# Which engine makes the low parts of the weights, when new weights are taken over, and where one drain stands, in a gated scan with two feed-forward layers

**Profile.** How to read it: one execution, slowest core, us unless ns; L and a number is a source line. 1 busy time by engine, 2 the same in 40 slices (tenths; PEclk the granted TensorE clock), 3 DMA queues, 4 the chain that set the end, 5 groups by cost and what they waited for, 6 DMA issues and landing times.

```text
span 2007.9 us, 28460 instructions
## 1 busy us (share of the span) xinstructions
PE 1975.6 (98%) x8699; PEld 1626.0 (81%) x8700; DVE 1614.2 (80%) x2463; ACT 1264.3 (63%) x2217; POOL 108.5 (5%) x102
## 2 busy tenths in 40 slices
PE   8899999999999999999999999999999999999999
PEld 5678888888888888888779888888888888888887
DVE  7888888888888888888887787787777877778776
ACT  6677777877777777777665554554555545555454
POOL 5500000000000000000530000000000000000000
PEclk9999999999999999999999999999999999999999
DMA  3210101101001011011110110100101101011000
GB/s 115 69 40 22 64 32 31 52 14 59 32 30 52 30 44 42 21 63 44 42 58 1 40 43 1 42 15 27 42 0 42 42 0 42 0 42 42 0 21 21
DMA packets 38215, 71.13 MB, mean 35 GB/s; under 512 B 3360, under 2 KB 5920, under 8 KB 38176
## 3 DMA queue, kind: packets, MB, share of 16 engines
q1 hardware_dynamic: 38176, 70.66, 10.4%
HBM read 45.75 MB, written 24.90 MB: 35 GB/s over the span
## 4 chain that ended last, share of the span: by engine, by line
PE 84%; DVE 8%; ACT 3%; issue 2%; POOL 1%; DMA 1%; SPq 0%; DVEq 0%; ACTq 0%
PE y_ps L297 15%; PE y_ps L298 15%; PE y_ps L299 15%; PE x_ps L289 7%; PE x_ps L288 7%; PE x_ps L287 7%; PE q_ps L288 4%; PE q_ps L287 4%; PE q_ps L289 4%; DVE full L758 3%; PE p_ps L287 2%; PE p_ps L289 2%; PE p_ps L288 2%; ACT full L532 2%; DVE g_lo L775 2%
## 5 line engine op out<-in xcount | busy, mean ns | idle before, releaser
L539 ACT CAST g_hi<-full 128x512 fp32r<-128x512 f32 (+1 forms) x768 | 472.7, 616 | 272.7 <-DVE full L758 137.6
L775 DVE TENSOR_TENSOR g_lo<-full,g_hi 128x512 fp32r<-128x512 f32 (+1 forms) x768 | 513.1, 689 | 141.9 <-ACT g_hi L539 136.8
L297 PE MATMUL y_ps<-g_hi,wo_hi 128*128 128x512 f32 (+1 forms) x1536 | 598.5, 390 | 15.5 <-DVE g_lo L775 9.6
L299 PE MATMUL y_ps<-g_hi,wo_lo 128*128 128x512 f32 (+1 forms) x1536 | 595.5, 388 | 0.0
L298 PE MATMUL y_ps<-g_lo,wo_hi 128*128 128x512 f32 (+1 forms) x1536 | 595.5, 388 | 0.0
L504 ACT COPY part<-x_ps 128x512 f32<-128x512 f32 (+1 forms) x576 | 331.5, 576 | 239.6 <-PE x_ps L289 234.2
L297 PEld LDWEIGHTS y_ps<-g_hi,wo_hi 128*128 128x128 f32 x1536 | 288.7, 188 | 84.1 <-DVE g_lo L775 15.5
L299 PEld LDWEIGHTS y_ps<-g_hi,wo_lo 128*128 128x128 f32 x1536 | 288.7, 188 | 57.2
L298 PEld LDWEIGHTS y_ps<-g_lo,wo_hi 128*128 128x128 f32 x1536 | 288.8, 188 | 56.5
L287 PE MATMUL x_ps<-x_hi,wi_hi 128*128 128x512 f32 (+1 forms) x768 | 299.1, 389 | 5.4 <-DVE x_lo L725 3.7
L288 PE MATMUL x_ps<-x_lo,wi_hi 128*128 128x512 f32 (+1 forms) x768 | 297.7, 388 | 0.0
(11 more groups left out here) (55 smaller groups left out, 1731.1 us busy)
## 6 DMA issues: line engine op xcount, KB each, us to landing
gate<-f_logit SPq DMA_DIRECT2D x44, 256.0 KB, 2.7
drive<-x SPq DMA_DIRECT2D x44, 256.0 KB, 2.9
y<-y_out SPq DMA_DIRECT2D x22, 512.0 KB, 2.8
raw<-y SPq DMA_DIRECT2D x22, 512.0 KB, 4.3
out<-y_out SPq DMA_DIRECT2D x21, 512.0 KB, 2.8
wi_stage<-w_in SPq DMA_DIRECT2D x16, 256.0 KB, 3.7
wo_stage<-w_out SPq DMA_DIRECT2D x16, 256.0 KB, 3.0
y_out<-f_logit SPq DMA_DIRECT2D x4, 224.0 KB, 3.8
```

What stands on the lines that cost most here:

```text
L297: nc.tensor.matmul(bank, hi, g_hi[:, g % 2, c, :W], start=start, stop=False, skip_group_check=True)
L299: return nc.tensor.matmul(bank, lo, g_hi[:, g % 2, c, :W], start=False, stop=stop, skip_group_check=True)
L539: nc.scalar.copy(g_hi[:, g % 2, c, :W], full[:, c, :W]).then_inc(g_hi_ready, 1)
L775: nc.vector.tensor_tensor(g_lo[:, par, c, :W], full[:, c, :W], g_hi[:, par, c, :W].bitcast(F32), ALU.subtract).then_inc(g_split, 1)
```

**Starting point.**

- median of three runs: 2009.64 us
- the profiled execution's own time: 2009.86 us
- its span, first to last instruction: 2007.9 us
- TensorE busy: 1975.6 us (98%)
- VectorE busy: 1614.2 us (80%)
- ScalarE busy: 1264.3 us (63%)
- GpSimd busy: 108.5 us (5%)
- mean granted TensorE clock: 0.998

**Computes.**

```python
sig = 1 / (1 + exp(-f_logit))
f = lower_bound + (1 - lower_bound) * sig;  i = 1 - f
for t in range(S):                      # the scan
    h = f[:, t] * h + i[:, t] * x[:, t];  y[:, t] = h
x = y.reshape(B * S, D)
h = x @ w_in;  x = (h - tanh(h)) @ w_out              # layer 1
h = x @ w_in2; out = maximum(0.01 * h, h) @ w_out2    # layer 2
```

**Change tried.** The low parts of all weights are made by VectorE instead of GpSimd: `wi_split` stands after `make_g(C11)` and `wo_split` after `make_g(C21)` of a slot, the two first splits between the x preparations at the start. GpSimd keeps the sums; they wait for `wi_ready` now. Layer 2's pairs are taken in 14 slots, from slot 1 of tile 11 to slot 6 of tile 12, by two tables. The third drain moves from the start of slot 1 to slot 0, between `round_g(C22)` and `round_g(C21)`. SyncE's loads are put in an order that fits.

```diff
+    WI_SLOT = (1, 3, 5, 7, 8, 10, 11, 13)
+    WO_SLOT = (2, 4, 6, 8, 9, 11, 12, 14)
+    def taken_over(s, g, slots):
+        if not isinstance(s, int) or s not in (LAST, SWITCH):
+            return None
+        at = 8 * (s - LAST) + g
+        return slots.index(at) if at in slots else None
@@ sync
-            for n in range(10, 16):
+            for n in (10, 11, 12):
                 load_wi(n)
                 load_wo(n)
+            load_wi(13)
             store(LAST, 1, 0)
             store(LAST, 1, 1)
+            sp.wait_ge(y_stored, 32 * LAST)
+            load_raw(SWITCH + 1)
+            load_wo(13)
+            for n in (14, 15):
+                load_wi(n)
+                load_wo(n)
             sp.wait_ge(y_stored, 32 * TILES)
-            load_raw(SWITCH + 1)
             load_raw(SWITCH + 2)
@@ scalar, slot
-                if g == 1 and not first:
-                    drain(s - 1, 1, 0)
...
-                if isinstance(s, int) and s == LAST and g >= 1:
-                    wi_round(GROUPS + g - 1)
-                if isinstance(s, int) and s == SWITCH and g == 0:
-                    wi_round(2 * GROUPS - 1)
+                j = taken_over(s, g, WI_SLOT)
+                if j is not None:
+                    wi_round(GROUPS + j)
... (wo_round in the same way)
                 round_g(s, g, C22, W)
+                if g == 0 and not first:
+                    drain(s - 1, 1, 0)
                 round_g(s, g, C21, W)
@@ vector
+            def first_wi_split_raw(): ...    # 384 columns, after x_split(0, X11, 0)
+            def first_wi_split_sums(): ...   # 512 columns, after x_split(0, T2, 1)
+            def wi_split(n):
+                g = n % GROUPS
+                dve.wait_ge(wi_hi_ready, n + 1)
+                nc.vector.tensor_tensor(
+                    wi_lo[:, g, :, :], wi_stage[:, n % 2, 1:8, :], wi_hi[:, g, :, :].bitcast(F32), ALU.subtract
+                ).then_inc(wi_ready, 1)
... (wo_split likewise, 512 columns)
                 make_g(q, par, C11, W, layer)
+                if first and g + 1 < GROUPS:
+                    wi_split(g + 1)
+                j = taken_over(s, g, WI_SLOT)
+                if j is not None:
+                    wi_split(GROUPS + j)
                 add_c22(q, par, W)
...
                 make_g(q, par, C21, W, layer)
+                if first:
+                    wo_split(g)
+                j = taken_over(s, g, WO_SLOT)
+                if j is not None:
+                    wo_split(GROUPS + j)
                 add_c12(q, par, W)
@@ gpsimd (all splits go)
             def sum_weights(n):
                 st = wi_stage[:, n % 2, :, :]
+                if n >= 2:
+                    pool.wait_ge(wi_ready, n - 1)
                 pool.wait_ge(wi_in[n % 2], 16 * (n // 2 + 1))
```

More of the change, by code:

```diff
@@ L598, in slot @@
                     wo_round(g)
[L599 to L602, removed]
+                j = taken_over(s, g, WO_SLOT)
+                if j is not None:
+                    wo_round(GROUPS + j)
                 if g == 7 and preps:
@@ L777, in split_g, with first_wi_split_raw, first_wi_split_sums, wo_split @@
                 ).then_inc(g_split, 1)
+            def first_wi_split_raw():
+                dve.wait_ge(first_wi_hi_ready, 1)
+                nc.vector.tensor_tensor(
+                    wi_lo[:, 0, W22:S1, :], wi_stage[:, 0, 1:4, :], wi_hi[:, 0, W22:S1, :].bitcast(F32), ALU.subtract
+                ).then_inc(first_wi_ready, 1)
+            def first_wi_split_sums():
+                dve.wait_ge(wi_hi_ready, 1)
+                nc.vector.tensor_tensor(
+                    wi_lo[:, 0, S1:, :], wi_stage[:, 0, 4:8, :], wi_hi[:, 0, S1:, :].bitcast(F32), ALU.subtract
+                ).then_inc(wi_ready, 1)
+            def wi_split(n):
+                g = n % GROUPS
+                dve.wait_ge(wi_hi_ready, n + 1)
+                nc.vector.tensor_tensor(
+                    wi_lo[:, g, :, :], wi_stage[:, n % 2, 1:8, :], wi_hi[:, g, :, :].bitcast(F32), ALU.subtract
+                ).then_inc(wi_ready, 1)
+            def wo_split(n):
+                g = n % GROUPS
+                dve.wait_ge(wo_hi_ready, n + 1)
+                nc.vector.tensor_tensor(
+                    wo_lo[:, g, :, :, :].rearrange("p f k n -> p (f k n)"), wo_stage[:, n % 2, :],
+                    wo_hi[:, g, :, :, :].rearrange("p f k n -> p (f k n)").bitcast(F32), ALU.subtract,
+                ).then_inc(wo_ready, 1)
             def slot(s, g, layer, prev, scans, preps):
@@ L836, in _ @@
             x_split(0, X11, 0)
+            first_wi_split_raw()
             sums13(0, 1)
@@ L840, in _ @@
             x_split(0, T2, 1)
+            first_wi_split_sums()
             scan(0, 3)
@@ L876, in sum_weights @@
                 nc.gpsimd.tensor_tensor(st[:, 7, :], st[:, 3, :], st[:, 5, :], ALU.subtract).then_inc(sums_w_ready, 1)
[L878 to L901, removed]
             def slot(s, g):
@@ L906, in slot @@
                         sum_weights(g + 2)
[L907 to L920, removed]
+                j = taken_over(s, g, WI_SLOT)
+                if j is not None:
+                    sum_weights(GROUPS + j)
             def tile(s):
@@ L927, in _ @@
             sum_weights(0)
-            first_wi_split()
             sum_weights(1)
```

**Outcome.** Faster: a run takes 0.79% less time than it did.

The changed kernel takes **1993.39 us** (median of 4 runs, 1992.62 to 1993.72), the kernel before beside it 2009.2 (4 runs): **0.9921 of the time, 95% interval 0.9908 to 0.9934**. Forecast were 1989.0 with 1980 to 2001. The profiled execution took 1993.17, its span 1991.2, at a granted TensorE clock of 0.998 as before. By the two profiled executions 16.7 us are won, by the medians 15.8; forecast were 20.6.

A forecast was written before the change was run, and what follows sets the result against it. TensorE holds 84% of the chain, so time is won only where it stands still; in tile 0 VectorE's loop decides. Tile 0 -6.9, start -1.0, drains -3.5, tile 11 -8.35, tile 12 -0.85: -20.6, forecast 1989, range 1980 to 2001.

The forecast's parts named there:

- Rival 3: VectorE pays GpSimd's split prices, 2.13 and 1.22 us; tile 0 +7, whole kernel +5.5 us slower, 2015; chance 0.04.
- rival 1: TensorE becomes the bound everywhere, tile 0 gives -16.6, whole kernel -34 us, 1976; chance 0.12.
- rival 4: Load order doesn't hold: weight pairs 14 and 15 late, two groups lose 5 us each, 1999; chance 0.20 with rival 2.
- Rival 2: GpSimd's sums block VectorE's layer-1 chain in full, 1.8 us a group; sum -9, 2001; chance 0.20 with rival 4.
- groups 5 to 7 ... 9.9 + 9.6 + 9.7: Tile 0's last three windows, without scans, take 29.2 us for 32.91, -3.7.
- 0.35 for each of ten tiles: Third drain moved to slot 0: of 0.5 us lost at each layer-1 boundary 0.35 is won, -3.5 in all.
- The start: Up to 34.10 us, VectorE's instructions shorten by about 1.7 us, added splits take some back: -1.0.
- groups 1 to 4: Tile 0's scan groups: VectorE's loop decides at 11.4 us each, four windows 48.78 to 45.6, -3.2.
- Tiles 11 and 12: Layer 2's weight splits fit except in tile 11's group 7: 82.4 for 90.75 (-8.35) and 75.4 for 76.25 (-0.85).

The follow-up runs named there:

- sums_cut: The changed kernel with each of GpSimd's four weight sums cut from 128 columns to 1: 1988.46 us, ratio 0.9888 to the kernel before.
- spread_only: The changed kernel, but GpSimd makes all splits as before, in the change's 14 slots and with its drain: 2002.85 us, ratio 0.997 to the kernel before.
- no_barrier: The changed kernel without TensorE's waits for all wo_lo ahead of tiles 1 and 13: 1993.06 us, ratio 0.9922 to the kernel before.
- wo_gap: in_gap with tile 0's wo_lo moved between full and g_lo of C12, its weights rounded a group earlier: 1989.03 us, ratio 0.9894 to the kernel before.
- drain_only: The kernel before with the third drain alone moved to slot 0 of the next tile: 2007.79 us, ratio 0.9992 to the kernel before.
- drain_back: The changed kernel with the third drain back at the start of slot 1: 1994.71 us, ratio 0.9929 to the kernel before.
- copy_first: in_gap with ScalarE's chain copy ahead of the gate in group 1 of every layer-1 tile: 1993.88 us, ratio 0.9915 to the kernel before.
- bend_first: wi_slots with ScalarE's bend of C21 (layer 2: leak) between first and second drain in every tile's slot 0: 1986.13 us, ratio 0.988 to the kernel before.
- in_gap: no_barrier with tile 0's wi_lo put between g_lo of C12 and drive, its weights rounded earlier: 1990.31 us, ratio 0.9899 to the kernel before.
- wi_cut: The changed kernel with VectorE's low parts of w_in after the first cut from 896 to 2 columns: 1989.07 us, ratio 0.9891 to the kernel before.
- wi_slots: wo_gap with layer 2's fourth wi pair taken in slot 4 instead of 7: 1987.9 us, ratio 0.989 to the kernel before.

**Why the prediction was right, and where it wasn't.**

**Right, with its mechanism:** the time is inside the range, 4 us over the forecast. VectorE takes the splits at its own price (1.086 and 0.681 us), its loop stays the limit of the scan groups in tile 0 (11.83 for the 11.5 predicted), tile 11 loses all but 1.1 us of its excess, the weights come in time, layer 2 doesn't move. Rival 3 is refuted by the price, rival 1 by the windows over 11 in tile 0 (groups 2 to 4), rival 4 by tile 12, where TensorE waits for no weight. Rival 2, the sums' full block, would have made the loop 12.9; sums_cut measured 0.6 us a group for its 1.8. (Four windows of 12.9 would be 2.8 us over the 48.78 of before, not the 3.1 of that rival's sum; it changes nothing.)

The Trainium skill, SBUF — State Buffer, section Who interferes with whom, was weighed in the prediction for the sums. The runs agree with its exclusive lock where the GpSimd instruction is long (2.19 us for a 0.69 instruction, spread_only, group 7). Four short sums a group cost VectorE's loop a third of the worst case (sums_cut).

**The step that failed** is "groups 5 to 7 ... 9.9 + 9.6 + 9.7". The windows are 10.29, 9.69 and 11.09, and 1.4 of the 1.9 us missing are in the last. VectorE's work was counted by length, not by when its last piece is wanted: wo_lo of group 7 is made late in the slot, and two products wait for it, the y product (0.88 in no_barrier) and, through the barrier ahead of tile 1, the first x product of the next tile (1.47 in the changed kernel). In the kernel before GpSimd made this split beside VectorE, and the barrier stood there too without having been looked at. no_barrier shortens the last window by 0.6 (0.3 to 0.6 net of tile 1); wo_gap, with the splits moved into VectorE's waits as well, shortens the three windows by 2.0 (31.08 to 29.04).

**Mis-sized, the drain:** "0.35 for each of ten tiles" was 0.16 for a typical one, 1.5 in all where 3.5 was predicted (drain_only, drain_back); the 0.4 that the table's 1.9 has over that stands in tile 1. The place was right; the return was not. The wait moves on to the chain copy, as foreseen, but more of it than foreseen: on ScalarE and TensorE of the changed kernel

```profile
694.51 0.56 ACT L521 COPY part<-x_ps 128x512 f32<-128x512 f32 x1
```

```profile
695.12 0.19 PEld L304 LDWEIGHTS x_ps<-x_hi,wi_hi 128*128 128x128 f32 x1 [0.42 <-ACT part L521]
695.13 0.50 PE L304 MATMUL x_ps<-x_hi,wi_hi 128*128 128x512 f32 x1
```

the weight load waits 0.42 us, and the matmul stream loses 0.27 there, over the first two matmuls behind the copy. Where the prediction let 0.15 come back, 0.3 did (10.2 to 10.52). copy_first shows why pulling one instruction forward needn't help: the gate, the copy and VectorE's q add follow each other, and it put the q add back. bend_first, which shortens the queue ahead of all three, took a good half. Tile 10 has its own loss of up to 0.3: the sums of the first two layer-2 weights lie there now (5.63 us of GpSimd; before those of one, 2.35). It takes 82.31 here, 82.0 in sums_cut, but also 82.04 in in_gap and 82.08 in no_barrier with the same sums, and 82.42 in drain_back, so the sums don't cost it in every execution.

**The start** was -0.5 for -1.0, at about the same granted clock in group 0 (0.71 and 0.72). That the two profiled executions agree in this is luck: the term is smaller than the 1.5 us between the changed kernel and no_barrier, which the clock makes. The agreement of groups 1 to 4 (-3.6 for -3.2) is luck in part too. Their windows are 10.11, 11.65, 11.82 and 11.56 for a forecast of 11.4 each; the first is short behind the window of 12.28 in which TensorE's clock was low (VectorE had a lead by then, as far as the windows tell). At the other clock (no_barrier, drain_back) the four take 46.0 and 46.3 for the forecast 45.6. Start and four windows as one, up to the end of group 4, are -4.2, -4.8 and -4.3 in these three executions, for -4.2.

**Tiles 11 and 12:** 82.68 for 82.4 and 75.49 for 75.4. The excess of tile 11 sits in group 7, as the prediction had it: 0.77 of 1.08 us are there, and wi_cut and wi_slots both give them back there (0.9 and 0.7, the second for 0.2 in group 5). Groups 2, 4 and 6, with a wo split each, are 0.1 over 10.20.

**What to carry to other kernels.**

Moving work to a busier engine can pay when the engine that had it took twice as long and blocked the other while at it: compare the price of the work in both places, and who is queued behind it, not the engines' busy shares. Where the receiving engine's loop is the limit, place the new work in the wait that this loop already has (in_gap, -2.7 us in four groups, for the same instructions), and look up every wait on its semaphore in the consumer's program, the ones between stages too. Of a wait removed ahead of several engines that follow each other, expect a part to come back at the next product: here two thirds, the net being 0.16 of 0.5 us. And before windows of a few us are compared between two profiles, look at the granted clock in and before them.

**What was not expected of the hardware.**

- A 128x896 subtraction took VectorE 1.086 us and GpSimd 2.12 (spread_only), a 128x512 one 0.681 and 1.29 (kernel before, tile 11): a factor of 1.9, and the earlier trace rows's line of 1.04 ns a column held.
- Four 128x128 sums of GpSimd a group, 3.4 us of its time with VectorE busy beside it (0.84 and 1.18 us for two of them, at 47.55 and 48.47; others take 0.46), cost VectorE's loop 0.6 us, while a single 2.12 us instruction cost the one beside it 1.5. That GpSimd's short ones are themselves stretched beside VectorE fits with a block in both directions; no run took this apart.
- After the same wait of 2.80 us TensorE's granted clock stayed at half until 32.6 us in one execution and was full from 29.6 on in another, with the same instructions. It made 1.35 us in group 0's window (12.28 and 10.93), of which all but some 0.7 were made good by the end of group 4, where VectorE's loop is the limit.
